# One VectorE copy for both output banks, score blocks at slots of their own, another set of GpSimd units, and split ends in a fused attention and feed-forward kernel

## The edit

The two copies of an output half become one instruction over both banks, into one buffer. Each score block gets a slot in its unit (slots count pairs of matmuls: 0 ahead of the scores, 4 after them, 5 and 6 inside the first value part, 7 ahead of the second, 8 and 9 inside it, 10 at the end), where before it stood ahead of the unit, between the value parts, or at its end. GpSimd makes the low parts of units 1, 4, 7, 10, 13, 15 and 16 in place of 0, 3, 6, 9, 12, 15 and 16, and VectorE's other small jobs move by one unit with them. At the end of attention one wait is dropped and the last unit but one goes to VectorE. The last token tile puts two second-stage chunks behind the last first-stage chunk, counts its four output banks one by one, and stores them as two DMAs.

```diff
+    BLOCK_AT = {17: 10, 0: 10, 2: 0, **{s: s + 1 for s in range(3, 10)}, 11: 0, **{s: s - 8 for s in range(12, 16)}}
-    POOL_UNITS = (0, 3, 6, 9, 12, 15, 16)
+    POOL_UNITS = (1, 4, 7, 10, 13, 15, 16)
...
-        LO_POOL = len(POOL_UNITS) * PAIRS
+        LO_POOL = len(POOL_UNITS) * PAIRS - 1
...
-            return n % UNITS in POOL_UNITS
+            return n % UNITS in POOL_UNITS and n != ALL - 2
...
-                dve.tensor_copy(tmpA[p % 2][:, a, :], obank[0]).then_inc(o_taken, 1)
-                dve.tensor_copy(tmpB[p % 2][:, a, :], obank[1]).then_inc(o_taken, 1)
+                dve.tensor_copy(outs[p % 2][:, :, a, :], psum[:, 6:8, 0:HALF]).then_inc(o_taken, 1)
...
-                    if u == 1 and not first:
+                    if u == 2 and not first:
                         v_hi(p, 1)
-                    if u == 4:
+                    if u == 5:
                         v_hi(p, 2)
-                    if u == 7:
+                    if u == 8:
                         w_hi(p)
...
+            def block_here(item, at, slot):
+                if item is not None and at == slot:
+                    score_max(*item)
...
                 for s, (vals, probs) in enumerate(((vH, pH[r]), (vL, pH[r]), (vH, pL[r]))):
+                    if s > 0:
+                        block_here(item, at, first_slot + s)
...
-                    if u % NC == LAG and item is not None:
-                        score_max(*item)
-                    score_t(p, u)
+                    at = BLOCK_AT.get(u, 10)
+                    block_here(item, at, 0)
+                    score_t(p, u, item, at)
+                    slot = 4
                     if u == UNITS - 1 and p + 1 < PAIRS:
                         turn_max(p + 1)
+                    block_here(item, at, slot)
                     if u % NC != LAG and n > LAG:
-                        values(n - LAG - 1, 1)
-                    if u % NC not in (0, LAG) and u != UNITS - 1 and item is not None:
-                        score_max(*item)
+                        values(n - LAG - 1, 1, item, at, slot)
+                        slot += 3
+                        block_here(item, at, slot)
                     if n >= LAG:
-                        values(n - LAG, 0)
+                        values(n - LAG, 0, item, at, slot)
+                        slot += 3
...
-                    if (u % NC == 0 or u == UNITS - 1) and item is not None:
+                    if item is not None and at >= slot:
                         score_max(*item)
...
-            pe.wait_ge(pv_done, 2 * ALL)
...
+                    if t == TILES - 1 and c == C2 - 2:
+                        continue
+                    if t == TILES - 1 and c == C2 - 1:
+                        second2(t, c - 2)
...
+            for half in range(2):
+                sp.wait_ge(last_act, half + 1)
+                sp.wait_ge(last_dve, half + 1)
+                m = slice(2 * half, 2 * half + 2)
+                sp.dma_start(out_v[:, m, span(t)], oS[t % 2][:, m, width(t)]).then_inc(out_stored[t % 2], 16)
```

More of the change, by code:

```diff
@@ L86, in block_kernel @@
         wstage = sb("wstage", [WSLICE])
-        tmpA, tmpB = [None, sb("tmpA1", [2, HALF])], [None, sb("tmpB1", [2, HALF])]
+        outs = [None, sb("outs1", [2, 2, HALF])]
         rsums = sb("rsums", [Q])
@@ L101, in block_kernel @@
         with ExitStack() as st:
-            tmpA[0], tmpB[0] = sb("tmpA0", [2, HALF], F32, st), sb("tmpB0", [2, HALF], F32, st)
+            outs[0] = sb("outs0", [2, 2, HALF], F32, st)
             kraw = sb("kraw", [S], F32, st)
@@ L239, in block_kernel @@
         out_taken = sem("out_taken")
+        last_act = sem("last_act")
+        last_dve = sem("last_dve")
+        last_summed = sem("last_summed")
         out_stored = [sem(f"out_stored{r}") for r in range(2)]
@@ L251, in span, with lane, lane_free @@
             return slice(t * TILE, min(TOK, (t + 1) * TILE))
+        def lane(t, c):
+            if t < TILES - 1:
+                return width(t)
+            wide = TOK - t * TILE
+            return slice(c // 2 % 2 * wide, c // 2 % 2 * wide + wide)
+        def lane_free(t, c):
+            return C2 * t + c - (1 if t < TILES - 1 or c < 2 else 3)
         def width(t):
             return slice(0, min(TILE, TOK - t * TILE))
-        LO_POOL = len(POOL_UNITS) * PAIRS
+        LO_POOL = len(POOL_UNITS) * PAIRS - 1
         LO_DVE = ALL - LO_POOL
         def by_pool(n):
-            return n % UNITS in POOL_UNITS
+            return n % UNITS in POOL_UNITS and n != ALL - 2
         def pool_order(n):
-            return n // UNITS * len(POOL_UNITS) + sum(1 for u in POOL_UNITS if u < n % UNITS)
+            return n // UNITS * len(POOL_UNITS) + sum(1 for u in POOL_UNITS if u < n % UNITS) - (n == ALL - 1)
         def lo_done(n):
@@ L326, in pack_sums @@
             def pack_sums(p):
-                sp.wait_ge(o_taken, 4 * (p + 1))
-                for tmp, row, into in ((tmpA[p % 2], D, 0), (tmpB[p % 2], 0, 1)):
+                sp.wait_ge(o_taken, 2 * (p + 1))
+                for hd, row, into in ((0, D, 0), (1, 0, 1)):
                     sp.dma_start(packed[own(into), :],
-                                 tmp[row:row + 1, :, :].rearrange("o a b -> o (a b)").rearrange("o (a b) -> o a b", a=D)
+                                 outs[p % 2][row:row + 1, hd, :, :].rearrange("o a b -> o (a b)").rearrange("o (a b) -> o a b", a=D)
                                  ).then_inc(sums_packed, 16)
@@ L379, in _ @@
                     pack_sums(PAIRS - 1)
+                if c == 3:
                     spread_rsums(PAIRS - 1)
@@ L401, in _ @@
             out_v = outT.rearrange("(m p) t -> p m t", p=P)
-            for t in range(TILES):
+            for t in range(TILES - 1):
                 sp.wait_ge(out_taken, (t + 1) * MC)
                 sp.dma_start(out_v[:, :, span(t)], oS[t % 2][:, :, width(t)]).then_inc(out_stored[t % 2], 16)
-            for e in range(2):
-                sp.wait_ge(out_stored[e], 16 * len(range(e, TILES, 2)))
+            t = TILES - 1
+            for half in range(2):
[3 more added lines that the diff above has]
+                sp.dma_start(out_v[:, m, span(t)], oS[t % 2][:, m, width(t)]).then_inc(out_stored[t % 2], 16)
+            sp.wait_ge(out_stored[0], 16 * (len(range(0, TILES, 2)) + 1))
+            sp.wait_ge(out_stored[1], 16 * len(range(1, TILES, 2)))
         @block.gpsimd
@@ L454, in normalize @@
                 need(pool, *before)
-                rows_of, tmp = own(hd), (tmpA, tmpB)[hd][p % 2]
-                pool.tensor_tensor(x_pair(p)[rows_of, :], tmp[rows_of, :, :].rearrange("p a b -> p (a b)"),
+                rows_of = own(hd)
+                pool.tensor_tensor(x_pair(p)[rows_of, :], outs[p % 2][rows_of, hd, :, :].rearrange("p a b -> p (a b)"),
                                    rsums[rows_of, :], ALU.mult).then_inc(normalized, 1)
@@ L484, in _ @@
                 n = UNITS * p
-                p_lo(n)
                 if more:
                     k_lo(p + 1, 2)
+                p_lo(n + 1)
                 if not first:
@@ L491, in _ @@
                     q_lo(p + 1, 1)
-                p_lo(n + 3)
+                p_lo(n + 4)
                 v_lo(p, 2)
@@ L495, in _ @@
                     sum_q(p + 2)
-                p_lo(n + 6)
+                p_lo(n + 7)
                 w_lo(p)
-                p_lo(n + 9)
+                p_lo(n + 10)
                 if more2:
@@ L501, in _ @@
                 if not first:
-                    normalize(p - 1, 1, (qL_ready, 2 * (p + 2) + 1) if more2 else lo_done(n + 9))
-                p_lo(n + 12)
+                    normalize(p - 1, 1, (qL_ready, 2 * (p + 2) + 1) if more2 else lo_done(n + 10))
+                    normalize(p - 1, 0, (normalized, 2 * p - 1))
+                p_lo(n + 13)
                 if more2:
                     k_lo(p + 2, 0)
-                if not first:
-                    normalize(p - 1, 0, (normalized, 2 * p - 1))
+                p_lo(n + 15)
+                if by_pool(n + 16):
+                    p_lo(n + 16)
+                if more:
+                    v_lo(p + 1, 0)
                 if more2:
                     k_lo(p + 2, 1)
[L510 to L514, removed]
+            normalize(PAIRS - 1, 1, lo_done(ALL - 3))
             normalize(PAIRS - 1, 0, (normalized, 2 * PAIRS - 1))
@@ L673, in tile2 @@
                     need(act, pr_done, n - 1)
-                    w = width(t)
+                    w, into = width(t), lane(t, c)
                     act.copy(aS[r][:, w], abbank[r][0][:, w]).then_inc(a_copied, 1)
                     act.wait_ge(pr_done, n + 1)
-                    need(act, pr_used, n - 1)
-                    act.copy(prH[r][:, w], pr[r][:, w]).then_inc(prH_ready, 1)
+                    need(act, pr_used, lane_free(t, c))
+                    act.copy(prH[r][:, into], pr[r][:, w]).then_inc(prH_ready, 1)
                     if c == C2 // 2 and not last:
@@ L685, in _ @@
```

(55 more changed lines are left out.)

## What the kernel has to compute

```python
q_pool = q.reshape(B, H, S // 2, 2, D).mean(axis=3)      # B 4, H 8, S 1152, D 64
scores = q_pool @ k.T / sqrt(D)
attn = exp(scores - max(scores)); attn = attn / (sum(attn) + 1e-9)
x = attn @ v                                             # as 2304 tokens x 512
g = silu(x @ w_in);  x = g @ w_out                       # 512 -> 2048 -> 512
h = ((x @ w1) * (x @ w2)) @ w3;  out = h @ w_out2        # 512 -> 1024 -> 512
```

## Where the time went without the edit

| what | us |
|---|---|
| median of 3 runs | 1308.18 (1308.13 to 1309.52) |
| the profiled execution: its own time | 1308.44 |
| the profiled execution: its span | 1306.6 |
| TensorE busy in the span | 1294.4 (99%) |
| VectorE, ScalarE, GpSimd busy | 606.8, 581.1, 366.7 |
| 200 to 300 us: TensorE, VectorE, ScalarE, GpSimd busy | 99.95, 78.38, 69.30, 66.13 |
| all of TensorE's waits that the profile shows | 6.7 |
| from a point of one head pair to the same point of the next (193.34 and 227.57 in the chain) | 34.23 |
| start to start of two pairs of 288-column matmuls that wait for nothing | 0.13 |
| starts of six pairs in a row at an output copy | 216.36, 216.64, 216.85, 216.98, 217.31, 217.55 |
| block of 384-column matmuls, start to start of its pairs without a wait | 0.18 |
| first matmul of the first network | 567.64 |
| last matmul begins, last two copies (0.65 and 0.76 long) begin, output DMA is issued | 1302.22, 1302.54, 1303.32 |

### Its profile

How to read it: one execution, slowest core, us unless ns; L and a number is a source line. 1 busy time by engine, 2 the same in 40 slices (tenths; PEclk the granted TensorE clock), 3 DMA queues, 4 the chain that set the end, 5 groups by cost and what they waited for, 6 DMA issues and landing times.

```text
span 1306.6 us, 26221 instructions
## 1 busy us (share of the span) xinstructions
PE 1294.4 (99%) x10980; PEld 1157.4 (89%) x10980; DVE 606.8 (46%) x934; ACT 581.1 (44%) x1050; POOL 366.7 (28%) x313
## 2 busy tenths in 40 slices
PE   8999999999999999999999999999999999999998
PEld 7999999999999999988888888888998888888888
DVE  6777777877777777533212112111146222222221
ACT  3666667666666666753322222222245212121111
POOL 4566666666666766520000000000000000000000
PEclk9999999999999999999999999999999999999999
DMA  4212222222222211011100000000043000000000
GB/s 139 65 59 69 74 74 73 74 74 74 74 73 74 73 55 38 19 51 49 32 1 1 1 1 1 1 1 32 18 158 117 1 1 33 1 33 1 33 18 31
DMA packets 25990, 58.59 MB, mean 45 GB/s; under 512 B 7184, under 2 KB 8720, under 8 KB 25872
## 3 DMA queue, kind: packets, MB, share of 16 engines
q1 hardware_dynamic: 25872, 56.91, 13.6%
HBM read 52.04 MB, written 4.79 MB: 43 GB/s over the span
## 4 chain that ended last, share of the span: by engine, by line
PE 98%; DVE 1%; DMA 0%; issue 0%; POOL 0%; ACT 0%; SPq 0%; DVEq 0%; POOLq 0%
PE psum L908 19%; PE psum L909 19%; PE psum L910 19%; PE psum L975 18%; PE psum L925 10%; PE psum L954 9%; PE psum L956 3%; DVE mx L701 1%; PE psum L936 1%; DMA kraw<-in_kT 0%; POOL kL L428 0%; PE psum L985 0%; DVE tmpB L746 0%; POOL qsum L470 0%; SPq L346 0%
## 5 line engine op out<-in xcount | busy, mean ns | idle before, releaser
L701 DVE TENSOR_REDUCE mx<-psum 128x2 f32<-128x768 f32 x240 | 228.6, 957 | 88.2 <-PE psum L925 88.2
L526 ACT ACTIVATE pH<-psum 128x576 fp32r<-128x576 f32 x288 | 188.1, 653 | 167.2 <-PE psum L956 164.1
L442 POOL TENSOR_TENSOR pL<-pF,pH 128x576 fp32r<-128x576 f32 x112 | 159.9, 1428 | 161.3 <-ACT pF L531 161.3
L845 DVE TENSOR_TENSOR gL<-gF,gH 128x512 fp32r<-128x512 f32 (+1 forms) x80 | 51.3, 641 | 306.1 <-ACT gH L606 306.0
L975 PE MATMUL psum<-pH,vH 64*128 64x288 f32 x1152 | 188.5, 300 | 1.5 <-DVE tmpB L746 1.0
L975 PE MATMUL psum<-pH,vL 64*128 64x288 f32 x1152 | 184.1, 292 | 0.0
L975 PE MATMUL psum<-pL,vH 64*128 64x288 f32 x1152 | 183.4, 291 | 0.0
L603 ACT ACTIVATE gF<-psum 128x512 f32<-128x512 f32 (+1 forms) x80 | 44.4, 555 | 267.1 <-PE psum L910 267.1
L735 DVE TENSOR_TENSOR pL<-psum,pH 128x576 fp32r<-128x576 f32 x176 | 132.1, 751 | 13.4 <-ACT psum L533 13.2
L975 PEld LDWEIGHTS psum<-pH,vH 64*128 64x128 f32 x1152 | 122.7, 185 | 8.0 <-issue 6.0
L975 PEld LDWEIGHTS psum<-pH,vL 64*128 64x128 f32 x1152 | 122.4, 184 | 0.0
(11 more groups left out here) (101 smaller groups left out, 2801.1 us busy)
## 6 DMA issues: line engine op xcount, KB each, us to landing
vraw<-in_v SPq DMA_DIRECT2D x16, 576.0 KB, 3.7
qraw<-in_qT SPq DMA_DIRECT2D x15, 576.0 KB, 4.7
kraw<-in_kT SPq DMA_DIRECT2D x15, 576.0 KB, 3.8
rsums<-recips SPq DMA_DIRECT2D x32, 144.0 KB, 3.0
wstage<-in_w_in SPq DMA_DIRECT2D x16, 256.0 KB, 4.6
fstage<-in_w3T SPq DMA_DIRECT2D x8, 512.0 KB, 4.6
w12stage<-in_w SPq DMA_DIRECT2D x8, 512.0 KB, 4.8
outT<-oS SPq DMA_DIRECT2D x4, 1024.0 KB, 4.1
```

Source lines behind the costliest of these rows:

```text
L442: pool.tensor_tensor(pL[r][:], pF[pool_order(n) % 2][:], pH[r][:].bitcast(F32), ALU.subtract).then_inc(pL_pool, 1)
L526: act.activation(pH[r][:], scores, ACT.Exp, scale=SCALE).then_inc(pH_ready, 1)
L701: dve.tensor_reduce(mx[:, qt, :, kb], bank[:, :, 0:KW], AX.X, ALU.max).then_inc(max_taken, 1)
L845: dve.tensor_tensor(gL[r][:, w], gF[:, w], gH[r][:, w].bitcast(F32), ALU.subtract).then_inc(gL_ready, 1)
```

## Expected

TensorE was taken to bound the kernel, its busy time hiding short stops in attention; 1.5 us a pair over 15 pairs (22 us) and about 1 at the ends gave 1285, plus 2 left for moved waits: 1287 us, between 1281 and 1300.

## Measured

The kernel now needs 1.1% less time.

| | before | after |
|---|---|---|
| median of 5 runs, us | 1308.18 | 1294.48 (1294.15 to 1295.61) |
| ratio to before, 95% interval | | 0.9894 (0.9880 to 0.9907) |
| span of the profiled execution, us | 1306.6 | 1292.7 |
| TensorE busy, us | 1294.4 | 1280.2 |

A forecast was written before the change was run, and what follows sets the result against it.

The forecast's parts named there:

- 1.8 us of hidden stops: Attention: a head pair takes 34.23 us, its matmuls back to back 32.4; 1.8 us is lost at blocks and output copies.
- The term for the output copies: Output copies: one longer copy and units 10 and 1 on GpSimd take back 0.7 of 1.0 us a pair.
- their distance becomes 2.0 and the wait should vanish: Score blocks: slots each one step later outlast the 1.93 us loop, saving 0.07 us on about 11 blocks, 0.8 a pair.
- The way to the other side: Attention: later reduces delay VectorE's pL, scores stop 0.2 us at 11 units a pair, 33 us, 1318; slower given 0.06.
- the end of attention and the last tile: End of attention and last tile: earlier copies and a smaller last store give about 1 us more.
- The 2 us left aside for waits that move elsewhere: Whole kernel: 2 us added to the 1285 us sum for waits that move elsewhere, giving 1287.

## Looking back

### Why the prediction had the direction and the range right and the gain too large

**The main cause.** The kernel went from 1308.18 to 1294.48 us, and most of it comes from which units GpSimd works on, together with the order of the small jobs that was changed along with them. With GpSimd's units and the order of the small jobs alone changed, the kernel before took 1299.08 us, 9.5 less; with these alone undone in the changed kernel it took 1307.81, and so the gain of the attention was gone. (That is 13.3 us for the same part: undone in the changed kernel, it also lengthens a stop at a block, from 0.22 to 0.40 us.) Before, TensorE's scores of units 3 and 12, the fourth of each query half, waited for the low part of a unit that VectorE could make only after it had copied the output banks; with that unit on GpSimd the score bank is emptied by ScalarE, and the wait of 0.20 us, and the 0.11 us that the next step is late, are gone, twice in each of 15 pairs of heads: 15 x 0.62 = 9.3 us. No run moves the units without the order of the small jobs. Of the other parts the new ends bring 2.4 us, the merged copy about 1, the slots under 1.

**Where the time was lost before.** The forecast read 1.8 us of hidden stops in each pair's 34.23 us from the distances between starts of matmuls, in two places: at the score blocks and at the output copies. Both places were right. The sum of stops in one pair of the kernel before is 0.82 us at the blocks and 1.06 at the copies.

**The term for the output copies held.** Forecast were 0.7 us a pair (TensorE stands at the output banks for the copy, and two units on for a low part queued behind it), by a copy shorter by 0.1 us and by the second stop going. Measured are 0.72 (1.06 to 0.34). The merged copy itself carries little of it: with two copies in the changed kernel it took 1295.84 us, 1.4 more (0.8 by the period), since one instruction over both banks takes 0.76 us where two took 0.82.

**The step that failed: "their distance becomes 2.0 and the wait should vanish: 0.07 on about 11 blocks, 0.8 us a pair."** The forecast took block, reduce and next block as a loop of 1.93 us through one pair of banks, 0.07 longer than the 1.86 us of matmuls between two blocks, and each new slot puts the block 0.13 us later than the last. Its mechanism was right for most blocks. A kernel in which each reduce takes 0.56 us in place of 0.96 (by leaving out half of the keys) lost all of these stops in mid-pair and came to 1291.92 us, so the 0.07 us is the wait for the reduce and not a cost of the block. With the new slots most of these small stops do go. But the sum at the blocks stayed (0.82 to 0.83 us a pair), and the slots' worth is 0.9 us in all, not 12. The small stops were nine a pair, 0.66 us, and not eleven, and two large ones took their place: with the old slots in the changed kernel it took 1295.39, and with the new slots alone the kernel before took 1310.23, no better than its runs of before. What the step left out is that a slot sets when TensorE reaches the block, while the block can start only when the reduce of the last one has ended, and that reduce waits in VectorE's queue. The forecast took 1.93 us as the loop of every block; behind an output copy it is longer: in one half of the pair the reduce stands behind the copy (0.76) and a cast (0.55), in the other behind a low part that itself waits 0.66 us for ScalarE. Those two blocks came 4 and 5 steps into their units, where the old place was 7 steps in, and waited 0.40 and 0.22 us (with the step behind each). The time fell inside the range because one of the two terms for the attention held and the range was wide enough for the other to be missing whole; that is no merit of the slots' term.

That VectorE does its instructions in the order of its queue, ready or not, is what made these stops: a reduce whose block had been scored started some 0.3 us late because an instruction ahead of it waited for ScalarE. The Trainium skill has this on its page "PSUM — Partial Sum Buffer", section "Engine vs sequencer instructions": the queues of ScalarE, VectorE and GpSimd are strictly first in, first out; the trace agrees, with the reduce at 214.62 us for a block whose last step started at 213.93.

**Tested by taking the stops away.** Moving the cast behind the reduce took the stop of 0.40 us away and gave 2.3 us (1292.20), not 6, because the block after it then met the other kind, a reduce behind the low part that waits for ScalarE. Moving the blocks behind such reduces later as well brought the stops at the blocks to 0.31 us a pair and the kernel to 1288.49 us. So 6.0 us more were there to be had, about half of the slots' forecast 12, with the cast moved and with other slots than those of the change. That last kernel was 2 us above its expected time: 0.08 us a pair, 1.2 in all, because the period fell by 0.32 and not by 0.40, and for the rest its profiled execution shows 1.1 us lost in the first pair of heads, where the granted clock was 0.52 from 28.0 to 31.5 us.

**The way to the other side** that the forecast named, VectorE's low parts coming late behind later reduces, did not happen: from the second pair on, no score step has a stop in the changed kernel. The delay ran the other way, from low parts and copies to reduces.

**The ends.** About 1 us was forecast for the end of attention and the last tile; they bring 2.4 by themselves (1306.17 us). The 2 us left aside for waits that move elsewhere fell far short of the 0.62 us a pair, 9 us in all, that the new stops at the blocks cost.

### What to carry to other kernels

When the busiest engine shows 99% and its waits sum to a few us, take the distances between the starts of its instructions and compare them with an undisturbed stretch: here 1.9 us in each 34.23 us period were stops that no busy time and no wait showed. If a loop through one buffer is just longer than the work between two uses, it isn't enough to move the use; write down for each use when the instruction that frees the buffer can start in its own engine's queue, with all that stands ahead of it, above all an instruction that waits for a third engine. And which engine makes a result next to a copy can be worth more than the copy's own length: 9.5 us by the assignment of units and job order, about 1 by the merged copy. Ask above all which engine empties the buffer that the busiest engine needs next.

### What the runs showed of the hardware

A stop of TensorE costs more than its wait: the step after the one that waited starts 0.07 to 0.11 us late as well (0.25 in place of 0.18 us on a block, 0.21 to 0.24 in place of 0.13 on a 288-column step), however short the wait was. Nine blocks a pair that missed their reduce by less than could be seen paid these 0.07 us each. No run here shows why. A wait that has long been met costs nothing: in the kernel with the short reduce, where the reduce ends 0.53 us ahead of the block (196.25 and 196.78), the blocks carry the same waits and their steps are 0.17 us apart.

A step that waits for a reduce or a copy of VectorE starts 0.14 to 0.15 us after the end of that instruction's row: 204.90 to 205.04 and 216.49 to 216.64 before, 195.72 to 195.86 and 197.04 to 197.19 after, 198.21 to 198.36 with the cast moved. Behind VectorE's low part it is 0.05 (217.26 to 217.31). So a block that seems to start in time, but 0.14 us behind the reduce, has waited for it.

In six of the twelve profiles the granted clock fell to the lower of its two levels (1.2 GHz in place of 2.4) for some 3 us in the first pair of heads, 0.51 to 0.59 over the stretch from 28.0 to 31.5 us where the other six read 1.00. In eleven of the twelve, with the fall and without it, TensorE had been busy for 2.2 of the 4 us before (24 to 28 us); in the twelfth, the kernel with the short reduce, it had been busy for all of them, and the clock stayed. The fall cost 1.1 us in the changed kernel with two copies (35.26 us from the last score step of the first pair's first unit to that of the second pair's, against the changed kernel's 34.13) and 1.5 in the kernel with the new ends alone (36.10 against 34.58 before).

Such stops hide in the profile because matmuls overlap in it. The Trainium skill says on its page "Perfetto Trace Analysis", section "Summary: the profiler window per engine type", that the end of a TensorE row is an estimated one; the trace agrees in so far as a 288-column matmul reads 0.29 to 0.34 us long while the next pair starts 0.13 us after it.

The same page, section "Optimization Strategy", reads a gap that keeps coming back on the engine that should be full as a possible lack of buffers; here it agrees for the blocks (one pair of banks, the 0.07 us), though a second pair of banks wasn't tried, since all eight are in use in the attention, and a shorter reduce was tried in its place.
